# Window transfers of 128 keys, the first maximum spread in halves, and two more layer 1 units in split form

**Trace summary.** One profiled execution on the slowest core, in us unless ns is written; L12 is line 12 of the kernel. 1 busy time (PEld: TensorE's weight loads), 2 busy tenths in 40 slices (PEclk: granted clock), 3 DMA queues, 4 the chain that ended last, 5 costly groups with the idle time before them and its releaser, 6 DMA issues.

```text
span 1270.9 us, 17056 instructions
## 1 busy us (share of the span) xinstructions
PE 1262.6 (99%) x5512; PEld 1028.7 (81%) x5512; DVE 994.3 (78%) x1134; ACT 1003.7 (79%) x1070; POOL 1122.8 (88%) x481
## 2 busy tenths in 40 slices
PE   8999999999999999999999999999999999999999
PEld 4667888888888888888888888888888888888887
DVE  6897887877978779788787797877978878767784
ACT  4697788878787888878887878788787888788676
POOL 5759999999999999999999999999999999989440
PEclk9999999999999999999999999999999999999999
DMA  9100000100001001000010000100100000000000
GB/s 350 47 20 24 19 17 17 34 17 17 17 17 33 17 17 33 10 23 17 17 33 17 17 17 17 33 17 17 33 7 27 17 17 26 9 17 18 1 8 18
DMA packets 18403, 35.74 MB, mean 28 GB/s; under 512 B 3264, under 2 KB 3648, under 8 KB 18112
## 3 DMA queue, kind: packets, MB, share of 16 engines
q1 hardware_dynamic: 18080, 35.10, 8.7%
q10 hardware_dynamic: 288, 0.20, 0.1%
HBM read 28.90 MB, written 6.39 MB: 28 GB/s over the span
## 4 chain that ended last, share of the span: by engine, by line
PE 98%; DMA 1%; SPq 0%; DVE 0%; issue 0%; ACT 0%; DVEq 0%
PE ps_ring L556 18%; PE ps_ring L554 18%; PE ps_ring L555 18%; PE ps_y L710 13%; PE ps_y L704 13%; PE ps_y L705 13%; PE ps_y L735 1%; DMA kv_sb<-in_kv_t 1%; SPq L353 0%; PE ps_two L656 0%; PE ps_y L684 0%; PE ps_ring L684 0%; DVE part_max L1215 0%; PE ps_ring L636 0%; DVE window_sum L1164 0%
## 5 line engine op out<-in xcount | busy, mean ns | idle before, releaser
L446 POOL TENSOR_TENSOR g_lo<-g,g_hi 128x1024 fp32r<-128x1024 f32 x351 | 899.8, 2597 | 78.3 <-DVE g L1310 74.4
L1055 ACT ACTIVATE g<-ps_ring 128x1024 f32<-128x1024 f32 x191 | 196.2, 1027 | 164.4 <-PE ps_ring L556 162.7
L1301 DVE SCALAR_TENSOR_TENSOR g_hi<-g,ps_ring 128x1024 fp32r<-128x1024 f32 x182 | 221.8, 1219 | 133.1 <-ACT g L1074 133.1
L705 PE MATMUL ps_y<-g_hi,w_lo 128*128 128x512 f32 x746 | 290.2, 389 | 0.0
L704 PE MATMUL ps_y<-g_hi,w_hi 128*128 128x512 f32 x746 | 290.2, 389 | 0.0
L710 PE MATMUL ps_y<-g_lo,w_hi 128*128 128x512 f32 x746 | 229.7, 389 | 0.0
L1310 DVE SCALAR_TENSOR_TENSOR g<-g,ps_ring 128x1024 f32<-128x1024 f32 x186 | 225.6, 1213 | 0.0
L1074 ACT ACTIVATE g<-g 128x1024 f32<-128x1024 f32 x186 | 197.9, 1064 | 5.2
L1057 ACT ACTIVATE g_hi<-ps_ring 128x1024 fp32r<-128x1024 f32 x191 | 194.8, 1020 | 3.6 <-PE ps_y L710 3.6
L1069 ACT ACTIVATE g<-ps_ring 128x1024 f32<-128x1024 f32 x186 | 191.7, 1031 | 1.6 <-PE ps_ring L556 1.6
L705 PEld LDWEIGHTS ps_y<-g_hi,w_lo 128*128 128x128 f32 x746 | 140.1, 188 | 29.1
(11 more groups left out here) (159 smaller groups left out, 1712.5 us busy)
## 6 DMA issues: line engine op xcount, KB each, us to landing
q_sb<-in_q_t SPq DMA_DIRECT2D x24, 256.0 KB, 3.7
kv_sb<-in_kv_t SPq DMA_DIRECT2D x12, 512.0 KB, 9.1
inv_sum<-inv_row SPq DMA_DIRECT2D x23, 256.0 KB, 3.3
out_t<-y_sb SPq DMA_DIRECT2D x23, 256.0 KB, 3.5
key_max<-max_row SPq DMA_DIRECT2D x22, 256.0 KB, 3.4
w_raw<-in_moe_w_in SPq DMA_DIRECT2D x2, 1024.0 KB, 17.5
max_row<-max_turned SPq DMA_DIRECT2D x23, 2.0 KB, 1.3
inv_row<-inv_turned SPq DMA_DIRECT2D x23, 2.0 KB, 1.3
```

The lines of the kernel that those rows point to most:

```text
L446: return nc.gpsimd.tensor_tensor(dst, src, upper.bitcast(F32), ALU.subtract)
L705: nc.tensor.matmul(dst[:, :], w_lo[:, f], r_hi[:, cols], start=False, stop=False)
L1055: nc.scalar.activation(g2[:, slot, :], ps_h2(it, k), ACT.Gelu_apprx_sigmoid).then_inc(g2_done, 1)
L1301: nc.vector.scalar_tensor_tensor(out=g1_hi[:, uu % 2, :], in0=g1[:, uu % 2, :], scalar=1.0, in1=ps_h1(it, k), op0=ALU.min, op1=ALU.max).th ...
```

**Timings so far.**

- median of 3 runs: 1273.33 us (1273.1 to 1273.94)
- profiled execution, its own time: 1272.71 us
- its span in the trace: 1270.9 us
- PE (TensorE matmul): 1262.6 us busy, 99%
- PEld (weight load): 1028.7 us, 81%
- DVE (VectorE): 994.3 us, 78%
- ACT (ScalarE): 1003.7 us, 79%
- POOL (GpSimd): 1122.8 us, 88%
- chain that ended last: PE 98%, DMA 1%
- granted TensorE clock: 1.00

**Task.**

```python
kv_pool = kv.reshape(B, H // r, r, W // r, r, C).mean(axis=(2, 4))
kv_flat = kv_pool.reshape(B, -1, C) @ w_sr
k = v = kv_flat
s = scale * (q @ k.transpose(0, 2, 1))
s = s - s.max(-1, keepdims=True)
a = np.exp(s)
a /= a.sum(-1, keepdims=True) + 1e-09
x = a @ v
h = x @ moe_w_in                       # layer 1
g = np.where(h >= 1, h, np.where(h <= -1, 0.0, (h + 1) ** 2 / 4))
y = g @ moe_w_out
h2 = y @ moe2_w_in                     # layer 2
out = (h2 / (1 + np.exp(-1.702 * h2))) @ moe2_w_out
```

**Patch.**

- The key windows come in four transfers of 128 keys and four of 64, in place of twelve of 64. Of each of the four large ones GpSimd sums 48 keys and VectorE 80; GpSimd also sums the first small one. The second query tile is projected ahead of the first scores, and one chunk of the second tile's scores goes ahead of the first tile's fifth.
- `spread` is written in two halves of 256 columns. The subtracting matmuls go by halves, with the first half of three chunks ahead of the second half of `spread`.
- The fifth and sixth layer 1 units (n = 4 and 5) are split: ScalarE copies the upper part, GpSimd subtracts for the lower part, and TensorE makes three fp32r passes. GpSimd makes their part of `w_lo` ahead and `v_lo` later.
- On VectorE, in the iteration of the fourth tile, `unit_full` of the layer 1 units stands ahead of the subtractions of the maximum (`shift`). Those of the fourth tile come after `unit_lower(PLAIN)`, and the folding of its maximum two units later. The third subtraction of the fourth tile, on GpSimd, no longer waits for VectorE's two.

```diff
@@ -24,13 +24,14 @@
     _, NK, WIN = kv_t.shape
     F = w_in1.shape[1]
     KC = NK // P
-    KG = 12
     FIRST_KEYS = 512
     LAST_KEYS = NK - FIRST_KEYS
     FIRST_CHUNKS = FIRST_KEYS // P
-    GK = NK // KG
-    FIRST_GROUPS = FIRST_KEYS // GK
-    POOL_GROUPS = (0, 2, 6, 8)
+    GK = P // 2
+    POOL_KEYS = 48
+    GROUPS = [(c * P, (c + 1) * P) for c in range(FIRST_CHUNKS)] + [(k, k + GK) for k in range(FIRST_KEYS, NK, GK)]
+    POOL_SUMS = [(c * P, c * P + POOL_KEYS) for c in range(FIRST_CHUNKS)] + [GROUPS[FIRST_CHUNKS]]
+    VECTOR_SUMS = [(c * P + POOL_KEYS, (c + 1) * P) for c in range(FIRST_CHUNKS)] + GROUPS[FIRST_CHUNKS + 1:]
     VP = C + 16
     T = 512
     NT = N // T
...
...
@@ -287,6 +290,8 @@
         RAMP = 4
         WHOLE = 3
         PLAIN = U + 2
+        EARLY = (4, 5)
+        HALVES_AHEAD = 3
         LAG1, LAG2 = 2, 1
         FIRST1, FIRST2 = 18, 29
         TAIL = U * NT - 21
@@ -315,13 +320,19 @@
         def plain(n):
             return isinstance(n, int) and n < PLAIN
 
+        def early(n):
+            return isinstance(n, int) and n in EARLY
+
         def g1_full(n, uu):
             return (g1_more if plain(n) and (n - PLAIN) % 4 >= 2 else g1)[:, uu % 2, :]
 
-        def wait_sums(eng, group):
-            by_pool = sum(1 for g in POOL_GROUPS if g <= group)
-            at_least(eng, summed, group + 1 - by_pool)
-            at_least(eng, pool_summed, by_pool)
+        def group_of(part):
+            return next(g for g, (first, end) in enumerate(GROUPS) if first <= part[0] and part[1] <= end)
+
+        def wait_sums(eng, chunk):
+            end = (chunk + 1) * P
+            eng.wait_ge(summed, sum(1 for part in VECTOR_SUMS if part[1] <= end))
+            eng.wait_ge(pool_summed, sum(1 for part in POOL_SUMS if part[1] <= end))
 
         def unit(it, k, behind):
             uu = (k - behind) % U
@@ -348,10 +359,10 @@
         @block.sync
         def _(sp):
             sp.dma_start(q_sb[:, 0, :], q_t[:, 0:T]).then_inc(q_loaded[0], 16)
-            for g in range(KG):
-                keys = slice(g * GK, (g + 1) * GK)
+            for g, (first, end) in enumerate(GROUPS):
+                keys = slice(first, end)
                 sp.dma_start(kv_sb[:, keys, :], kv_t[:, keys, :]).then_inc(kv_loaded[g], 16)
-                if g == 1:
+                if g == 0:
                     sp.dma_start(q_sb[:, 1, :], q_t[:, T:2 * T]).then_inc(q_loaded[1], 16)
             for m, w in enumerate((w_in1, w_out1, w_in2, w_out2)):
                 dst = w_raw[:, m * WF:(m + 1) * WF]
@@ -430,9 +441,9 @@
             nc.gpsimd.memset(minus_ones[:, :].bitcast(F32), -1.0).then_inc(ones_ready, 1)
             nc.gpsimd.memset(v_sb[:, :, C:C + 1], 1.0).then_inc(ones_ready, 1)
 
-            def sum_windows(turn, g):
-                keys = slice(g * GK, (g + 1) * GK)
-                pool.wait_ge(kv_loaded[g], 16)
+            def sum_windows(turn):
+                keys = slice(*POOL_SUMS[turn])
+                pool.wait_ge(kv_loaded[group_of(POOL_SUMS[turn])], 16)
                 for level, width in enumerate((8, 4, 2)):
                     if level:
                         pool.wait_ge(windows_halved, turn * 3 + level)
@@ -484,9 +495,17 @@
                     at_least(pool, g1_used, n - 1)
                     lower(g1_lo[:, slot, :], g1[:, slot, :], g1_hi[:, slot, :]).then_inc(g1_lo_done, 1)
 
+            def early_lower(n):
+                pool.wait_ge(early_hi_done, n - EARLY[0] + 1)
+                lower(g2_lo[:, n % 2, :], g1_full(n, n), g2_hi[:, n % 2, :]).then_inc(early_lo_done, 1)
+
+            def v_lower():
+                pool.wait_ge(v_hi_done, 1)
+                lower(v_lo[:, :, :], v_sb[:, :, 0:C], v_hi[:, :, :]).then_inc(v_lo_done, 1)
+
             def fourth_shift(p):
                 pool.wait_ge(max_spread, 3 * 16)
-                pool.wait_ge(shifted, 2 * PAIRS + p)
+                pool.wait_ge(shifted, 2 * PAIRS)
                 pair = s_keys(3, 1, slice(2 * p, 2 * p + 2))
                 nc.gpsimd.tensor_tensor(pair, pair, spread_keys_max(3)[:, :].unsqueeze(1).to_broadcast([P, 2, T]),
                                         ALU.subtract).then_inc(shifted, 1)
@@ -508,10 +527,10 @@
                     if k == 3 and is_tile(it + 1):
                         q_lower(it + 1, q_lo[:, :], q_sb[:, 1 - half, :], q_hi[:, :])
 
-            for turn, g in enumerate(POOL_GROUPS):
-                sum_windows(turn, g)
+            for turn in range(len(POOL_SUMS)):
+                sum_windows(turn)
             w_upper(0, 0)
-            pool.wait_ge(max_masked, 1)
+            pool.wait_ge(max_masked, 2)
             w_lower(0, 0)
             pool.wait_ge(k_copied, 2)
             pool.wait_ge(k_hi_done, 2)
@@ -530,15 +549,17 @@
             q_lower(3, q_lo[:, :], q_sb[:, 1, :], q_hi[:, :])
             w_lower(3, 0)
             w_lower(3, 1)
-            pool.wait_ge(v_hi_done, 1)
-            lower(v_lo[:, :, :], v_sb[:, :, 0:C], v_hi[:, :, :]).then_inc(v_lo_done, 1)
             w_upper(1, 0)
             w_upper(1, 1)
+            w_out1_lower(EARLY[0], EARLY[-1])
+            for n in EARLY:
+                early_lower(n)
             pool.wait_ge(g1_used, U // 2)
             w_out1_lower(PLAIN - U, U // 2 - 1)
             q_upper_and_lower(RAMP, 0)
             pool.wait_ge(g1_used, U)
-            w_out1_lower(U // 2, U - 1)
+            w_out1_lower(EARLY[-1] + 1, U - 1)
+            v_lower()
             for k in range(U):
                 if k == 5:
                     fourth_shift(2)
@@ -570,7 +591,7 @@
                 if c == 0:
                     pe.wait_ge(q_copied, t + 1)
                 if t == 0:
-                    wait_sums(pe, 2 * c + 1)
+                    wait_sums(pe, c)
                 elif c == 2:
                     pe.wait_ge(s_early, 1)
                 elif c == 3:
@@ -630,11 +651,20 @@
                              lower[:, :]).then_inc(scores_ready, 1)
 
             def subtract_maximum():
+                def half(c, h):
+                    cols = slice(h * T // 2, (h + 1) * T // 2)
+                    return nc.tensor.matmul(ps_s(0, c)[:, cols], minus_ones[:, :], spread[:, cols], start=False,
+                                            stop=True, skip_group_check=True)
+
                 pe.wait_ge(ones_ready, 1)
                 pe.wait_ge(max_masked, 1)
+                for c in range(HALVES_AHEAD):
+                    half(c, 0)
+                pe.wait_ge(max_masked, 2)
                 for c in range(KC):
-                    last = nc.tensor.matmul(ps_s(0, c), minus_ones[:, :], spread[:, :], start=False, stop=True,
-                                            skip_group_check=True)
+                    if c + HALVES_AHEAD < KC:
+                        half(c + HALVES_AHEAD, 0)
+                    last = half(c, 1)
                     if c < 2:
                         last.then_inc(chunk_subtracted, 1)
                     elif c % 2 == 1:
@@ -807,18 +837,24 @@
                     slot = uu % 2
                     if uu == 0:
                         at_least(pe, y1_lo_done, tt)
-                    if plain(n):
+                    if early(n):
+                        pe.wait_ge(w_lo_done[1], 1)
+                        pe.wait_ge(early_hi_done, n - EARLY[0] + 1)
+                        layer_out_upper(ps_y1, 1, uu, g2_hi[:, slot, :])
+                        pe.wait_ge(early_lo_done, n - EARLY[0] + 1)
+                        layer_out_lower(ps_y1, 1, uu, g2_lo[:, slot, :]).then_inc(g1_used, 1)
+                    elif plain(n):
                         if n == 0:
                             pe.wait_ge(w_loaded[1], 16)
                         pe.wait_ge(g1_done, n + 1)
                         layer_out_plain(ps_y1, 1, uu, g1_full(n, uu)).then_inc(g1_used, 1)
                     else:
                         if is_number(n, PLAIN):
-                            pe.wait_ge(w_lo_done[1], 1)
-                        if is_number(n, U + U // 2):
                             pe.wait_ge(w_lo_done[1], 2)
+                        if is_number(n, U + EARLY[-1] + 1):
+                            pe.wait_ge(w_lo_done[1], 3)
                         if is_number(n, 2 * U):
-                            pe.wait_ge(w_lo_done[1], 3)
+                            pe.wait_ge(w_lo_done[1], 4)
                         pe.wait_ge(g1_hi_done, n + 1 - PLAIN)
                         layer_out_upper(ps_y1, 1, uu, g1_hi[:, slot, :])
                         if last_unit(n):
@@ -913,8 +949,8 @@
             project_q(0)
             for _ in range(4):
                 nc.tensor.matmul(ps_two[:, 0, 0:P], ident[:, :], ident[:, :], start=True, stop=True)
+            project_q(1)
             whole_scores(0, 0)
-            project_q(1)
             whole_scores(1, 0)
             for c in range(1, 3):
                 whole_scores(0, c)
@@ -923,8 +959,8 @@
             whole_scores(0, 3)
```

(56 more changed lines are left out.)

**Outcome.** About level: a run takes 0.17% more time than it did.

The changed kernel took 1275.84 us (median of 22 runs, 1274.38 to 1276.29) and the kernel before 1273.09 us (22 runs, 1272.2 to 1274.51). The ratio is 1.0017 with a 95% interval of [1.0012, 1.0023]: slower by 2.75 us, and 3.4 us above the 1272.4 us of the prediction's sum. The profiled execution took 1276.12 us, its span is 1274.3 us. The changed kernel's times fall into two groups: 8 executions with a mean granted clock of 1.000 (median 1274.39 us) and 14 with 0.998 or 0.999 (median 1275.98 us).

The account below looks back on a forecast made before the run. TensorE was taken to bound the kernel from the first scores on; 0.72 + 0.25 + 0.1 - 0.2 = 0.87 us gave 1272.4 us, 0.07% less, counted as no change. No range was given, only about 1274.2 us for the other side.

Parts of the forecast that it names:

- the term for new waits: VectorE's fourth-tile subtractions ahead of the upper part of the twelfth layer 1 unit: 0.2 us of new TensorE wait.
- The two units in split form: Fifth and sixth layer 1 units: six fp32r passes replace one float32 product each, saving TensorE 2 x 0.36 = 0.72 us.
- the prediction's premise: TensorE bounds the kernel from the first scores on, so savings on or ahead of it reach the end almost whole.
- The first maximum in halves: First maximum: three half subtractions move ahead of the second half of the spread multiplication, 0.25 us gained.
- The transfers: Window loading at the start, until 20.63 us: four transfers fewer with the same bytes, 0.1 us gained.
- The way to the other side: Late fourth-tile subtractions delay VectorE's values over 1 us for two units running, GpSimd's lower parts add: about 1274.2 us.

**Why the prediction of no change was wrong.**

**The main cause.** The change puts two of VectorE's subtractions of the fourth tile's maximum ahead of its values of the twelfth layer 1 unit, while GpSimd works on SBUF too. VectorE closes that unit at 89.2 us. TensorE, which had come 1.15 us earlier than before, waits 2.59 us for it, and in most executions it then runs at 1.2 GHz for 3.4 us. The new order alone, put into the kernel before, made it slower by 2.8 us (1276.01 against 1273.21; by its trace 2.57 us came from the order); the whole change costs 2.75 us. So the split is not needed for the loss, though no run left out the split alone. With the two subtractions moved behind that unit, the changed kernel took 1273.23 us instead of 1275.84.

**The step that failed: the term for new waits.** The prediction set 0.2 us against the gains, since VectorE had 1.31 us free before that unit and the two subtractions were put at 2.4 us together. It named the right product and the right unit. At the durations that the operations have alone there would have been no wait at all, by an estimate from the trace (unit closed near 86.0 us, TensorE there at 86.5). Three things made the term 4.5 us instead (from 1.15 us ahead to 3.39 us behind):

- *The price of the two subtractions.* They took 4.56 us and not 2.4 (3.42 us the first, 1.22 the second), and VectorE's lower part ahead of them 2.41 us and not 1.31, because operations of GpSimd ran beside them. With GpSimd's own subtraction cut from 512 to 16 columns, that lower part took 1.22 us and TensorE's wait fell by 1.19 us. The Trainium skill ("SBUF — State Buffer", "Terms") says that VectorE and GpSimd compete for a shared pair of ports, which one of them holds for a full instruction while the other is blocked. The trace agrees where both read two operands from SBUF (1.22 us alone, 2.29, 2.41 and 3.42 beside GpSimd); with one operand in PSUM, VectorE's operation stayed at 1.21 us. The kernel before already had this sign: its subtractions of the maximum have a mean of 2.06 us over all 63, against 1.22 us for the one at 78.10 us, where GpSimd idled.
- *Where they came from.* In the old order one of them stood at 75.47 us and the other at 78.10 us, while VectorE was ahead of TensorE and GpSimd had nothing to do for most of the time. The move took them from cheap slots and put them where VectorE's lateness stops TensorE. Of the free 1.31 us, 0.43 us was left after the stretched lower part (82.47 to 82.90 us), and the two subtractions made VectorE 4.0 us late for ScalarE's values.
- *The clock.* The prediction had no term for it. Behind the wait the granted clock is 0.50 for 3.4 us, which costs 1.7 us. Executions whose mean clock stayed at 1.000 took 1274.39 us and the others 1275.98. By the longest wait of each profiled execution: with 2.59 us 14 of 22 executions lost clock (mean below 1.000), with 2.41 us (the new order alone) 3 of 11, with 1.40 us (GpSimd's subtraction cut) none of 11, with 0.93 us (VectorE's order put back) 1 of 11, and with 0.44 us none of 22. Where in those other executions the clock fell was not recorded; only one profile shows a fall.

**The two units in split form, predicted at 0.72 us.** Right: TensorE gained 0.76 us there in the changed kernel (0.66 to 0.77 in the other four kernels that have the split), and it never waited for the new copies and lower parts. But the gain reached the end in none of them, against the prediction's premise that what is saved on TensorE arrives almost whole, because TensorE then arrives earlier at units that VectorE closes no earlier. With the old order and the old waits, TensorE was 0.72 us ahead in the middle of the ramp and 0.28 us behind after it.

**The first maximum in halves, predicted at 0.25 us.** This term was wrong too. The subtracting matmuls do start 0.26 us sooner after the start of the multiplication, but ScalarE's first exponential comes no sooner (6.33 us after the last window's landing, 6.25 before), and at the fourth tile's first layer 1 product 0.03 us is left (41.56 us after the landing, 41.59 before). Over all traces the halves give 41.52 to 41.58 us there, and the whole form 41.55 and 41.59.

**The transfers, predicted at 0.1 us.** Open. The last window landed 0.48 us earlier in the profiled execution, but over all traces it landed at 20.15 to 20.72 us with the new transfers and at 20.63 and 21.48 us with the old ones. No run had the transfers alone.

**The way to the other side.** The prediction named it: late subtractions that delay VectorE's values and eat the gain, at 1274.2 us. That is near the 1274.39 us of the executions that kept the clock, but its way was another: TensorE waited once, for one unit and not for two in a row, VectorE's own operations were stretched, and the fall of the clock was not in it.

**A first explanation that fell.** I expected that putting VectorE's order back would bring the whole gain to the end (1271.9 us). It took 1273.84 us. The changed kernel also lets GpSimd's subtraction (the third of the fourth tile) start without waiting for VectorE's two, and in the old order it then ran beside one of them, which took 2.29 us instead of 1.22. With that wait put back as well the kernel took 1272.81 us, as expected from this collision. Moving the two subtractions behind the twelfth unit did not bring the gain to the end either (1273.23 us): TensorE lost 1.56 us at later places, to GpSimd's lower part and to VectorE's copies of the scores.

**What to carry to other kernels.**

Before an operation moves on VectorE, look at what GpSimd does in the new place: where both read two operands from SBUF, price the operation at its duration beside GpSimd (here 2.3 to 3.4 us) and not alone (1.2 us), and add the same to what stands behind it. A wait on GpSimd that looks needless can be what keeps the two apart; in the old order its absence cost 1.03 us here. A matmul that starts sooner is worth nothing until what waits for it starts sooner: the halves moved 0.26 us on TensorE and none of it on ScalarE. And a gap on a TensorE that never idled is to be priced with the clock behind it: 2.6 us of waiting cost another 1.7 us in most executions.

**What I had not expected of the hardware.**

- One gap of 2.59 us (in the profiled execution), after more than 50 us without a recorded wait, was followed by a granted clock of 0.50 for 3.4 us. Of 22 executions of the same program 14 had a mean clock below 1.000, and 8 did not. So one change has two times, 1274.39 and 1275.98 us, and a single profile shows only one of them.
- The stretching goes both ways: GpSimd's lower part took 3.39 us beside VectorE's and 2.38 us alone. Spans on GpSimd are rough, but the engines' ends fit each other: GpSimd's subtraction ends at 81.39 us, and VectorE's operation that began at 80.06 ends 1.08 us later.
